# A long-convolution and gated dense kernel: first dense tile's rows loaded in parts, last frequency taken from SBUF, filler matmuls in the gap between the stages

### Which function is being tuned?

```python
h_filt = (np.maximum(pos_emb @ w1, 0.0) @ w2) * window
u = x * v
Uf = np.fft.rfft(u, n=2 * S, axis=1)
Hf = np.fft.rfft(h_filt, n=2 * S, axis=0)
y = np.fft.irfft(Uf * Hf[None], n=2 * S, axis=1)[:, :S]
t = (x * y).reshape(B * S, D)
h = t @ w_in
g = np.maximum(h, 0.0) + alpha * np.minimum(h, 0.0)
out = g @ w_out
```

### What does the change do?

Eight things are altered. (1) The last frequency is copied from PSUM into `Y`'s free half, not into `Bs`, with no wait for a store. (2) The first tile's rows are loaded in four pieces of frequencies 0 to 87 and 88 to 89, and the last frequency's rows come straight from SBUF, two small transfers from SyncE's queue and two from ScalarE's. (3) The store of the last frequency follows those loads. (4) The first two tables and gates are loaded at frequencies 82 to 85. (5) Frequencies 0 and 90 do 6 of 12 products, since their sines are zero. (6) The second tile's sum, difference, conv, gate and split stand at chunks 5, 7, 10, 12, 13 and 14 of the first tile, where they stood at 0, 4, 6, 8, 10 and 12. (7) Filler matmuls of 384 columns run on TensorE: 8 ahead of the last inverse, 24 after it, 7 after the first conv. (8) The last pair's `gl` is made by VectorE.

```diff
--- before.py
+++ after.py
@@ -301,6 +301,20 @@
 
             return x.rearrange("q r (t d) -> q r t d", t=3)[:, :, 0:3:2, :]
 
+        def evacuated(k):
+
+            return Y[:, (k + 1) % 2, :, :] if k == K1 - 1 else Bs[:, k % 2, :, :]
+
+        def load_late(eng, k, t):
+
+            for n in range(2):
+                row = 64 * t + 1 + n
+                eng.dma_start(pq[0][k:k + 1, t, :, n, :], evacuated(k)[row:row + 1, :, 0:D]).then_inc(pq_loaded[0], 16)
+
+        def first_tile(i, late, j):
+
+            return late if i == 0 else j
+
         def weight_piece(s):
 
             pair, when = (s - W_FROM) // 2, (s - W_FROM) % 2
@@ -366,7 +380,7 @@
             def store_b(k):
                 sp.wait_ge(b_evac, k + 1)
                 sp.dma_start(bd[k].rearrange("r b n d -> n (r b) d"),
-                             Bs[:, k % 2, :, :].rearrange("q r (b d) -> q (r b) d", b=B))\
+                             evacuated(k).rearrange("q r (b d) -> q (r b) d", b=B))\
                   .then_inc(b_stored[k % 2], 16)
 
             def reload(j):
@@ -415,13 +429,28 @@
                     load_weights(past - LOT)
                 if k % 2 and LOT + WL <= past < 2 * LOT + WL:
                     reload(past - WL)
-            for g in range(2):
-                load_table(g)
-            for i in range(2):
-                load_gate(i)
-            for k in range(K1 - 3, K1):
-                store_b(k)
-
+                if k in (K1 - 9, K1 - 7):
+                    load_gate((k - K1 + 9) // 2)
+                if k in (K1 - 8, K1 - 6):
+                    load_table((k - K1 + 8) // 2)
+
+            def load_first(k0, k1):
+
+                for t in range(2):
+                    row = 64 * t + 1
+                    sp.dma_start(pq[0][k0:k1, t, :, 0:2, :], bd[k0:k1, :, 0, row:row + 2, :]).then_inc(pq_loaded[0], 16)
+
+            store_b(K1 - 3)
+            store_b(K1 - 2)
+            for p in range(2):
+                sp.wait_ge(b_stored[p], (K1 - 3) // 2 * 16)
+            load_first(0, K1 - 3)
+            sp.wait_ge(b_evac, K1)
+            load_late(sp, K1 - 1, 0)
+            for p in range(2):
+                sp.wait_ge(b_stored[p], (K1 - 1) // 2 * 16)
+            load_first(K1 - 3, K1 - 1)
+            store_b(K1 - 1)
 
             for p in range(2):
                 sp.wait_ge(b_stored[p], KTOT[p] * 16)
@@ -448,7 +477,7 @@
                 sp.wait_ge(o_evac, i + 1)
                 sp.dma_start(out[:, i * W:(i + 1) * W], ob[:, i % 2, 0:W]).then_inc(o_stored[i % 2], 16)
 
-            for c in range(RINGS - 1):
+            for c in range(1, RINGS - 1):
                 load_part(c)
             for i in range(NT):
                 if 1 <= i < NT - 1:
@@ -470,7 +499,7 @@
             pool.wait_ge(w_loaded, W_LOADS * 16)
             pool.tensor_scalar(oma[:, :], al[:, :], -1.0, 1.0, ALU.mult, ALU.add).then_inc(oma_ready, 1)
 
-            for p in range(1, CHUNKS // 2, 2):
+            for p in range(1, CHUNKS // 2 - 1, 2):
                 pool.wait_ge(gh_ready, p + 1)
                 pool.tensor_tensor(gl[:, p % GP, :, 0:W], gf[p % FP][:, :, 0:W], gh[:, p % GP, :, 0:W].bitcast(F32),
                                    ALU.subtract).then_inc(gl_pool, 1)
@@ -547,11 +576,17 @@
                 neg = [fneg[:, p, h, :] for h in range(2)]
                 re, im_ = [[a[:, p, r, :] for a in (Ah, Al)] for r in range(2)]
                 x_re, x_im = x_ps[:, p, 0, 0:NSIG], x_ps[:, p, 1, 0:NSIG]
-                product(x_re, cos, re, True, False)
-                product(x_re, sin, im_, False, True)
-                product(x_im, cos, im_, True, False)
+                only_real = k in (0, K1 - 1)
+                product(x_re, cos, re, True, only_real)
+                if not only_real:
+                    product(x_re, sin, im_, False, True)
+                    product(x_im, cos, im_, True, False)
                 pe.wait_ge(fneg_ready, k + 1)
-                product(x_im, neg, re, False, True).then_inc(x_ready, 1)
+                product(x_im, neg, re, only_real, True).then_inc(x_ready, 1)
+
+            def keep_busy(n):
+                for _ in range(n):
+                    pe.matmul(o_ps[:, 1, 0:384], weight(W1H, 0), wa[0][:, 0:3, :], start=True, stop=True)
 
             def inverse(k):
                 p = k % 2
@@ -563,9 +598,12 @@
             for s in range(K1 + 2):
                 if s < K1:
                     products(s)
+                if s == K1 + 1:
+                    pe.wait_ge(w1l_ready, 3)
+                    keep_busy(8)
                 if s >= 2:
                     inverse(s - 2)
-
+            keep_busy(24)
             pe.wait_ge(b_evac, K1)
             def conv(i):
                 q, g = i % RINGS, i // 2
@@ -595,7 +633,10 @@
             def back(q):
                 i, j, p = q // FC, q % FC, q // 2
                 if q % 2 == 0:
-                    pe.wait_ge(gl_pool if p % 2 else gl_dve, p // 2 + 1)
+                    if p == CHUNKS // 2 - 1:
+                        pe.wait_ge(gl_dve, p // 2 + 2)
+                    else:
+                        pe.wait_ge(gl_pool if p % 2 else gl_dve, p // 2 + 1)
                 ps = o_ps[:, i % 2, 0:W]
                 high, low = gh[:, p % GP, q % 2, 0:W], gl[:, p % GP, q % 2, 0:W]
                 if j == 0 and i >= 2:
@@ -607,6 +648,7 @@
                     mm.then_inc(o_ready, 1)
 
             conv(0)
+            keep_busy(7)
             pe.wait_ge(w1l_ready, WP)
             pe.wait_ge(w2l_ready, WP)
             for q in range(CHUNKS + LAG):
@@ -617,7 +659,7 @@
                     hidden(q)
                 if q >= LAG:
                     back(q - LAG)
-                if j == 6 and i + 1 < NT:
+                if j == first_tile(i, 10, 6) and i + 1 < NT:
                     conv(i + 1)
 
         @block.scalar
@@ -666,9 +708,12 @@
 
             def evacuate_b(k):
                 act.wait_ge(b_ready, k + 1)
-                if k >= 2:
+                if 2 <= k < K1 - 1:
                     act.wait_ge(b_stored[k % 2], (k // 2) * 16)
-                act.activation(Bs[:, k % 2, :, :], b_ps[:, k % 2, :, :], ACT.Copy).then_inc(b_evac, 1)
+                act.activation(evacuated(k), b_ps[:, k % 2, :, :], ACT.Copy).then_inc(b_evac, 1)
+                if k == K1 - 1:
+                    act.wait_ge(b_evac, k + 1)
+                    load_late(act, k, 1)
 
             def evacuate_filter(k):
                 p = k % 2
@@ -728,7 +773,7 @@
                     negative(q)
                 if q % 2 == 0 and q >= 2:
                     g_high(q // 2 - 1)
-                if j == 10 and i + 1 < NT:
+                if j == first_tile(i, 13, 10) and i + 1 < NT:
                     z_high(i + 1)
                 if j == LAG and 1 <= i < NT:
                     evacuate_out(i - 1)
@@ -830,7 +875,7 @@
 
             def pair_sum(c):
                 q = c % RINGS
-                dve.wait_ge(pq_loaded[q], 32 * (c // RINGS + 1) + (32 if c // 2 == NG - 1 else 0))
+                dve.wait_ge(pq_loaded[q], 32 * (c // RINGS + 1) + (32 if c // 2 == NG - 1 else 0) + (96 if q == 0 else 0))
                 if c >= RINGS:
                     dve.wait_ge(conv_ready, c - RINGS + 1)
                 dve.tensor_tensor(bb[q][:, 0, :, :, :], pq[q][:, 0, :, :, :], pq[q][:, 1, ::-1, :, :], ALU.add)
@@ -875,16 +920,16 @@
                 i, j = q // FC, q % FC
                 if q < CHUNKS:
                     activate(q)
-                if q % 4 == 2:
+                if q % 4 == 2 or q == CHUNKS:
                     g_low(q // 2 - 1)
                 if i + 1 < NT:
-                    if j == 0:
+                    if j == first_tile(i, 5, 0):
                         pair_sum(i + 1)
-                    if j == 4:
+                    if j == first_tile(i, 7, 4):
                         pair_difference(i + 1)
-                    if j == 8:
+                    if j == first_tile(i, 12, 8):
                         gate(i + 1)
-                    if j == 12:
+                    if j == first_tile(i, 14, 12):
                         z_low(i + 1)
```

### What did one profiled run look like?

How to read it: one execution, slowest core, us unless ns; L and a number is a source line. 1 busy time by engine, 2 the same in 40 slices (tenths; PEclk the granted TensorE clock), 3 DMA queues, 4 the chain that set the end, 5 groups by cost and what they waited for, 6 DMA issues and landing times.

```text
span 1669.4 us, 26951 instructions
## 1 busy us (share of the span) xinstructions
PE 1640.6 (98%) x9518; PEld 1580.7 (95%) x9518; DVE 1338.3 (80%) x2108; ACT 1191.5 (71%) x2265; POOL 483.5 (29%) x262
## 2 busy tenths in 40 slices
PE   8999999999699999999999999999999999999998
PEld 7899888888599999999999999999999999999998
DVE  5756999999587888878887888878888788878886
ACT  2344667777377777777777777777777777777776
POOL 0000000000043444433334444334444333444433
PEclk9999999999799999999999999999999999999999
DMA  8979689996502111121111211111111211111100
GB/s 209 296 244 292 185 237 305 292 264 177 162 19 61 54 45 45 45 64 45 45 45 51 64 45 45 45 56 52 45 45 45 65 50 45 45 50 58 45 20 15
DMA packets 158914, 167.66 MB, mean 100 GB/s; under 512 B 10432, under 2 KB 136924, under 8 KB 158780
## 3 DMA queue, kind: packets, MB, share of 16 engines
q1 hardware_dynamic: 158268, 165.75, 34.2%
q10 hardware_dynamic: 512, 0.18, 0.0%
HBM read 115.10 MB, written 50.79 MB: 99 GB/s over the span
## 4 chain that ended last, share of the span: by engine, by line
PE 96%; DMA 1%; issue 1%; DVE 1%; ACT 1%; POOL 0%; POOLq 0%; ACTq 0%; SPq 0%
PE f_ps L591 11%; PE f_ps L593 11%; PE o_ps L605 11%; PE o_ps L603 11%; PE f_ps L592 11%; PE o_ps L604 11%; PE a_ps L511 7%; PE b_ps L561 4%; PE x_ps L536 4%; PE x_ps L537 4%; PE x_ps L538 4%; PE y_ps L582 3%; PE y_ps L581 3%; PE a_ps L495 1%; PE r_ps L485 1%
## 5 line engine op out<-in xcount | busy, mean ns | idle before, releaser
L861 DVE SCALAR_TENSOR_TENSOR gf<-ng,oma,f_ps 128x390 f32<-128x390 f32 x1024 | 611.5, 619 | 160.9 <-ACT ng L708 153.1
L475 POOL TENSOR_TENSOR gl<-gf,gh 128x780 fp32r<-128x780 f32 x256 | 482.9, 1886 | 874.7 <-ACT gh L712 874.7
L708 ACT ACTIVATE ng<-f_ps 128x390 f32<-128x390 f32 x1024 | 501.7, 490 | 205.9 <-PE f_ps L593 191.0
L712 ACT ACTIVATE gh<-gf 128x780 fp32r<-128x780 f32 x512 | 438.7, 857 | 70.5 <-DVE gf L861 66.0
L591 PE MATMUL f_ps<-zh,wa 128*128 128x390 f32 x1024 | 355.4, 347 | 1.9 <-DVE zl L851 1.9
L603 PE MATMUL o_ps<-gh,wa 128*128 128x390 f32 x1024 | 349.3, 341 | 2.1 <-POOL gl L475 2.1
L593 PE MATMUL f_ps<-zh,wa 128*128 128x390 f32 x1024 | 348.9, 341 | 0.0
L605 PE MATMUL o_ps<-gh,wa 128*128 128x390 f32 x1024 | 348.3, 340 | 0.0
L592 PE MATMUL f_ps<-zl,wa 128*128 128x390 f32 x1024 | 347.2, 339 | 0.0
L604 PE MATMUL o_ps<-gl,wa 128*128 128x390 f32 x1024 | 347.0, 339 | 0.0
L866 DVE TENSOR_TENSOR gl<-gf,gh 128x780 fp32r<-128x780 f32 x256 | 248.9, 972 | 67.0 <-ACT gh L712 59.1
(11 more groups left out here) (58 smaller groups left out, 1827.1 us busy)
## 6 DMA issues: line engine op xcount, KB each, us to landing
xvb<-in_xv SPq DMA_DIRECT2D x64, 392.0 KB
fm<-dft SPq DMA_DIRECT2D x91, 256.0 KB, 3.4
bd<-Bs SPq DMA_DIRECT2D x91, 256.0 KB, 3.6
pq<-bd SPq DMA_DIRECT2D x124, 182.0 KB
spill<-sp_sb SPq DMA_DIRECT2D x72, 192.0 KB, 4.1
A<-spill SPq DMA_DIRECT2D x36, 384.0 KB, 5.4
xgb<-in_xg SPq DMA_DIRECT2D x64, 195.0 KB, 3.1
out<-ob SPq DMA_DIRECT2D x64, 195.0 KB, 2.1
```

The source lines that it names most:

```text
L475: pool.tensor_tensor(gl[:, p % GP, :, 0:W], gf[p % FP][:, :, 0:W], gh[:, p % GP, :, 0:W].bitcast(F32), ALU.subtract).then_inc(gl_pool, 1)
L708: act.activation(ng[:, q % NR, 0:W], f_ps[:, q % FR, 0:W], ACT.Relu, scale=-1.0).then_inc(ng_ready, 1)
L712: act.activation(gh[:, p % GP, :, 0:W], gf[p % FP][:, :, 0:W], ACT.Copy).then_inc(gh_ready, 1)
L861: dve.scalar_tensor_tensor(gf[p % FP][:, q % 2, 0:W], ng[:, q % NR, 0:W], oma[:, j:j + 1], f_ps[:, q % FR, 0:W], ALU.mult, ALU.add).then_i ...
```

### How fast was the old version?

| what | value |
|---|---|
| median of 3 runs | 1669.95 us (1668.54 to 1670.15) |
| the profiled execution's own time | 1671.17 us |
| its span | 1669.4 us |
| TensorE busy | 1640.6 us (98%) |
| VectorE busy | 1338.3 us (80%) |
| ScalarE busy | 1191.5 us (71%) |
| GpSimd busy | 483.5 us (29%) |
| mean granted TensorE clock | 0.99 |
| `gl` of two chunks on GpSimd, mean | 1886 ns |
| `gl` of two chunks on VectorE, mean | 972 ns |
| longest wait of TensorE | 11.1 us, ahead of the first conv |

### What was expected?

TensorE was taken to bound both big stages, leaving gap, cold restart and tail to gain: 5.2 + 1.9 + 0.5 + 1.0 + 0.9 = 9.5 us off 1669.95, giving 1660.5 us, range 1657 to 1664.5.

### What happened to the run time?

About level: a run takes 0.39% less time than it did.

The changed kernel takes 1664.3 us, the median of 7 runs (1662.17 to 1667.75), against 1670.15 us before (7 runs, 1668.54 to 1674.03). The ratio is 0.9961, 95% interval [0.9948, 0.9975]: 0.39% faster, 4.2 to 8.7 us. The forecast was 1660.5 us with a range up to 1664.5 us; three of the seven runs after lie above that (1665.18, 1665.7 and 1667.75 us).

The account below looks back on a forecast made before the run.

Parts of the forecast that it names:

- the gap's part: Between the two big stages: the last small row load lands about 5 us sooner; with missing products counted in, 5.2 us.
- the filler's term: First conv after the gap: TensorE kept busy avoids the granted clock of 0.50 and gives back 1.9 us.
- the first tile's: Filling of the dense stage's pipeline in its first tile: a net gain of 0.5 us.
- Its first half: In the gap: the last copy out of PSUM goes into a free buffer, avoiding a wait for a 4.38 us store.
- strongest way to slower: Moved tables and gates delay last frequencies, stalling TensorE some 4 us in each of four: about 1675 us; slower had 0.02.
- Its second half: In the gap: only two first-tile frequencies and two small direct loads stay behind the copy; 88 are fetched before.
- The clock term, 1.9 us: First conv and its entry after the gap: with TensorE kept busy, 1.9 us lost to clock 0.50 comes back.
- The filling of the dense pipeline: First tile: some 3 us lost before; less cold time, but new waits for TensorE; net gain 0.5 us.
- the two waits: First tile: TensorE's uncovered wait for GpSimd's first subtraction, and about 1 us for the second tile's input.
- The first frequency's six products: Start of the frequency stage: the first frequency saves six products, worth 1.0 us.
- The tail's 0.9 us: End of the kernel: GpSimd's 1.83 us subtraction becomes VectorE's 0.97 us, a gain of 0.9 us.

### Why was the prediction right in its direction and its sum too large?

The prediction added up 9.5 us and came to 1660.5 us, within 1657 to 1664.5 us. The medians differ by 5.85 us. The median of 1664.3 us lies only 0.2 us inside the range, and three of seven runs lie outside it, so that it fell inside is partly luck. The forecast of the direction and of the gap's part was right; the filler's term failed, and the first tile's had the wrong sign.

**The main cause of the measured gain is the order of transfers in the gap between the two stages.** From the first inverse after the last product to the first tile's sums it took 13.68 us before and 9.30 us after. With that order alone put into the old kernel (the moved tables and gates included) it took 9.04 us, and the whole kernel took 0.9978 of the time before [0.997, 0.9987]. With the order of copy, store and row loads put back in the changed kernel, and the tables and gates left where the change puts them, the ratio went from 0.9961 to 0.9981. The prediction counted 5.2 us for this together with the last frequency's six missing products; the two measure 4.38 us and 1.04 us (the step between the last two groups of inverses is 1.90 us instead of 2.94), 5.42 us together. This term was right.

**Its first half had another cause than the prediction gave.** It said that the last copy out of PSUM comes sooner because it goes into a free buffer and waits for no store. With the tables and gates of the dense stage moved alone, and the old buffer kept, the copy came 2.07 us sooner (6.15 to 4.08 us after the first inverse) and the ratio was 0.9985 [0.9976, 0.9994]. With the old buffer and the wait back in the changed kernel it came no later than in the changed kernel, 4.37 us. Before, two tables and two gates, just under 1 MB, were issued ahead of the last stores; in that stretch the mean busy share of the transfer engines was 0.96 to 1.08 in five of the six windows of 1 us from 434 to 440 us, and the store that the copy waits for took 4.38 us. Without them a store takes 2.3 us, and the wait costs 0.06 us at most (4.08 us with the old buffer, 4.02 us with the free one, in two kernels without filler). The prediction had set these moved loads down as a thing of no cost and, as its strongest way to slower, as a danger (4 us of standstill in each of four frequencies); they were a gain. In the frequency loop they cost next to nothing: of the last eleven steps from one group of inverses to the next, each 2.94 us long before, only one of 3.06 us and one of 3.20 us are longer in all seven kernels with moved loads. That the profile named the store as the releaser was true; what made the store slow stood in the queue ahead of it.

**Its second half was right**: reading back only two frequencies behind the copy, with the last one straight from SBUF, takes 4.9 to 5.1 us from copy to sums in every kernel that has it, and 7.45 to 7.65 us in every one that hasn't.

**The clock term, 1.9 us, is the step that failed.** The prediction counted 1.9 us in full for filler matmuls that keep TensorE busy and its clock up through the first conv; it gave no chance that the clock falls all the same. In the changed kernel's own profile they did (sums to first dense matmul 5.30 us, 7.00 before). In two other kernels that are the same up to this point (one with GpSimd's last subtraction, one with the second tile's old places), the granted clock fell to 0.50 within the first conv after 2.33 and 2.36 us of idle time that the filler leaves (2.20 us in the changed kernel), and the stretch took 6.56 and 6.90 us. Without any filler it took 7.00 us, the copy ahead of it came 0.33 us sooner, and the kernel's time was the same: ratio 0.996 [0.9947, 0.9972] without, 0.9961 with. So the filler was worth 0.1 to 1.7 us in the one stretch, less 0.3 us ahead of it, and nothing that the whole times show; they leave room for some 3 us either way. The runs hint that the clock matters where it holds: three of the changed kernel's seven had a mean granted clock of 0.997 or 0.998 and took 1662.2 to 1662.9 us, the other four 0.995 or 0.996 and 1664.3 to 1667.8 us. That mean is over the whole span, the start of the frequency stage included, so what share of it is the gap's isn't shown. The Trainium skill, "TensorE: Matmul & The Clock Gate", section "What's actually happening", says that the lower clock is the resting state and that the gate's window runs freely and doesn't begin with the kernel; three different outcomes of one and the same instruction order agree with that.

**The filling of the dense pipeline was counted as 0.5 us gained and was a loss.** From first dense matmul to the third tile's conv it took 26.26 us before and 27.15 us after. The nearest pair starts at the lower clock in both: 26.27 us with the old places of the second tile's work (the old kernel with the new order alone) and 28.26 us with the new ones (the changed kernel without filler), a difference of 2.0 us, though that pair also differs in the clock's later course. The prediction had named the two waits: 0.95 us for GpSimd's first subtraction and 1.22 us for the second tile's input. It had missed that the second tile's sum on VectorE, at its new place, meets GpSimd's subtraction: 1.53 to 1.54 us in all four kernels with the new place, 0.68 us in all four with the old. How much of the loss is the sum's and how much the waits' isn't shown apart. The Trainium skill, "SBUF — State Buffer", section "SBUF: two separate sides", says that a VectorE instruction with two SBUF inputs and a GpSimd instruction that reads SBUF exclude each other for a whole instruction; the trace agrees: GpSimd's, begun first, ends at 457.85 us (455.99 and 1.86 us), and the sum ends 0.55 us behind it, at 458.40. Putting the old places back gained nothing that the runs show (ratio 0.9963 [0.995, 0.9975]): TensorE, at the higher clock by then, waited twice for 0.9 us there, and then the clock fell again for some 3.4 us. Neither place is shown to be better in time.

**The first frequency's six products were worth the 1.0 us forecast.** From the first product to the first inverse it took 7.48 us with all products and 6.47 or 6.48 us with half, at the higher clock, and 9.34 and 7.98 to 8.03 us at the lower one: 1.0 or 1.3 us. In the two profiles first compared this was hidden, 8.22 against 7.98, because the clock was low for longer in the one after (about 5.8 us against 3.4).

**The tail's 0.9 us was right, and the clock sometimes adds to it.** VectorE's subtraction saves 0.88 us at the same clock (4.18 to 3.30 us). With GpSimd's, two of four profiles also lose 0.7 and 0.8 us to the lower clock in the last six matmuls, with VectorE's none of four.

Put together, with what the traces show: 2.0 us from the moved tables and gates, 2.6 us from the read-back, 2.0 to 2.4 us from the missing products, 0.9 to 1.7 us in the tail, minus 0.9 to 2.0 us in the first tile, filler about nothing: 5.5 to 7.8 us. The ratio says 4.2 to 8.7 us. The predicted 9.5 us was too much by the filler's 1.9 us and the wrong sign of the first tile. Runs of one kernel also differ by 3 to 8 us, and, with the same code up to there, the first product began at 164.3 to 166.4 us in the eight profiles; the parts of about 1 us are read from stages, not shown by the whole time.

### What carries over to other kernels?

When a copy waits for a store, look at what was put into the same queue ahead of the store before giving it another buffer: moving some 1 MB of loads a few steps earlier did nearly all that the free buffer was meant to do (2.07 us of 2.13). Compare a chain that crosses stages in stages, from one mark to the next, and in more than one profile, when the parts are of the size of a low clock phase. Filler matmuls that leave an idle stretch of 2 us ahead of the work are a bet and not a saving: here the clock held in one profile of three. And work moved to a later place must be checked against what the neighbouring engine does there.

### What did the runs show of the hardware that wasn't expected?

- The granted clock fell after short idle stretches: within the first conv after 2.33 and 2.36 us idle (it held through 2.20 us in the third profile with the same instructions), and once after two stretches of 0.9 us with work between them, while it held through 1.0 us in four tails of four and 1.9 us in two tails of four. The idle time alone doesn't tell when: after TensorE's last matmul in the gap the clock fell within 1.2 us in the kernel before, and only after 4.8 us, at the start of the first conv, in the changed kernel with the old order of the gap.
- A sum of 91x512 elements from two SBUF tiles on VectorE took 1.53 us beside a GpSimd subtraction that had begun 0.9 us earlier, and 0.68 us alone. GpSimd's subtraction started first kept its own 1.86 us.
- Four transfers of 1 KB each took 0.57 to 0.72 us each only to issue, nearly as long as the 182 KB row loads (0.79 us): the two on SyncE's queue take 1.44 us ahead of the next load.
